# Turning the rows of a routed expert layer: TensorE transposes exchanged for quarter-row gathers and VectorE block transposes

## The chip, the cores and the metric

The kernel runs on one core of a Trainium2 chip. The metric is the device time of one execution in microseconds (us); three runs of the kernel before are given by their median and their ends. A profile of one execution lies beside them. Five engines run side by side, each with its own instruction stream, and meet only at semaphores: TensorE (PE, its weight loads as PEld), VectorE (DVE), ScalarE (ACT), GpSimd (POOL) and SyncE (SP), which issues most of the DMAs.

## The reference, cut

Three layers follow each other: a retention-like attention, a dense layer with a gate, and a layer of eight experts of which each token uses one. The change lies in the last.

```python
def _moe2_ref(x, w_gate, w_local, w1, w2):
    B, S, D = x.shape                        # 2, 768, 512
    logits = np.einsum('bsd,de->bse', x, w_gate)
    ...
            e = fresh_e if s == 0 or local_gate[b, s] < 0.5 else prev_e
            p = softmax(logits[b, s])
            h = np.maximum(x[b, s] @ w1[e], 0.0)     # w1: 8 x 512 x 1024
            out[b, s] = p[e] * (h @ w2[e])           # w2: 8 x 1024 x 512
```

## The kernel before

**The front of the kernel** (some 200 us) does attention, then the dense layer with its convolution and gate. It ends with the rows of x, 12 tiles of 128 tokens by 512 channels. Each tile is copied from PSUM to `x2n` and stored to HBM as `x2_rows`. The last tile is computed in two halves of 256 columns (`x2_half`, PE). Meanwhile the router works out which expert each token uses, and a table `gidx`: for block g of at most 128 tokens of one expert, column g holds the token number for each of the 128 partitions. `sidx` and `pslot` hold the same for the way back.

**The expert phase** runs over blocks (here 17, numbered 0 to 16), expert by expert; an expert has as many blocks as its tokens need. From the trace the experts 0 to 7 have 2, 5, 1, 3, 2, 2, 1 and 1. For each block:

- POOL gathers the 128 rows of x from HBM into `xg` (one indirect DMA of 128 rows of 2 KB, `gather`, L453). `xg_free` says that `xg` may be overwritten.
- PE turns the rows with four 128x128 transposes into the PSUM bank `psXT` (`turn_x`, L1236), since the channels must lie on the partitions. ACT copies the result to `xT[:, 0]`, rounded (`x_hi`, L638), and DVE subtracts to get the low part `xT[:, 1]` (`x_lo`, L921). Each product of the kernel is made of three: high by low, low by high, high by high (`three`, lines 996, 997, 998), each 512 columns in the expert phase.
- First layer: 4 channel groups by 2 halves of the 1024 hidden columns, three products each (`w1_part`), 24 products. ACT applies the relu to each half (`relu`, L632).
- PE turns each half of the relu's result by four transposes (`turn_h`, L1262), ACT makes the high part (`h_hi`, L643), DVE the low part (`h_lo`, L929).
- Second layer: 8 groups of three products (`w2_part`), 24 products.
- ACT scales the result of the block *before* out of PSUM into `os_` (`evac_before`, L650) at the start of a step, and POOL scatters it to the output (`scatter_before`, L463).

The order is written out by hand. One block is a `step` on each engine. PE's step is: first layer's half 0 (12 products), 6 of half 1, `turn_h(g, 0)`, 6 more, `turn_x(g + 1)`, 3 products of the second layer, `turn_h(g, 1)`, 21 more. ACT's is: evac, relu 0, h_hi 0, relu 1, x_hi of the next block, h_hi 1. DVE's is: h_lo 0, x_lo of the next block, h_lo 1. 

**Weights.** Each expert's weights (two times 2 MB) are loaded raw by SP and split into high parts by ACT (`weights_hi`, L584, eight pieces of 128x1024) and low parts by DVE (`weights_lo`, L916). These pieces stand between steps: two after the first step of an expert, and at the end of its last block two more and then three of the expert after next; one stands within the first step, behind relu 0. An expert with a single block has the two, the two and the three in one run of seven. So ACT's queue at the end of an expert reads: h_hi 1, the casts, evac, relu 0 of the next expert's first block. A DMA of SP for the next weights waits for the low parts that free the raw buffer.

**The start of the expert phase** differs: block 0 takes its rows partly from `xg` (`first_rows`, L1178) and partly by products of the last two tiles with one-hot matrices (`last_rows`, L1168), all into `psX0`, in between the products of `x2_half` and the first expert's. Block 1 is gathered once the last tile is stored (L502), and turned by `turn_x(1)`.

Of the kernel before, what the change touches and what calls it, by code (L numbers as in the profile page):

```python
# [47 lines left out]
WPE = 8  # L48
KEEP_ABOVE = -1.5 * 2.0 ** -23
# [14 lines left out]
C_END = C_ONE + 1  # L64
# [7 lines left out]
def constants():  # L72
# [27 lines left out]
    c[:, C_ONE] = 1.0  # L100
    first = np.zeros((P, C_FIRST))
# [7 lines left out]
def build(nc, qkv, w_in, conv_w, w_out, w_out_t, w_gl, w_exp, decay_c, const_c, first_c, out):  # L109
# [37 lines left out]
    hs = at("hs", [P, FF], F32, 140)  # L147
    os_ = at("os", [P, DM], F32, 194)
# [36 lines left out]
    idr = top("idr", [BE, BE], F32R)  # L185
    warm = top("warm", [P, 512], BF16)
    gidx = top("gidx", [P, NTAB], F32)
# [4 lines left out]
    gnow = top("gnow", [P, 1], U32)  # L192
# [3 lines left out]
    ident = con[:, C_ID:C_ID + P]  # L196
    out_rows = out.rearrange("b s d -> (b s) d")

    ctx = ExitStack()
    with ctx:  # L200
# [75 lines left out]
        gathered, rows_known = sem("gathered"), sem("rows_known")  # L276
# [22 lines left out]
        psP1, psHT, psXT, psO = bank(0, 2), bank(2, 2), bank(4), bank(5)  # L299

# [22 lines left out]
        def _(sp):  # L323
# [47 lines left out]
            for n in range(2):  # L371
                h = slice(DM // 2 * n, DM // 2 * n + DM // 2)
                sp.wait_ge(x2_out, TT + n)
                sp.dma_start(x2_rows[T - P:T, h], x2n[:, (TT - 1) % 3, h]).then_inc(x2_stored[(TT - 1) % 3], 16)
# [31 lines left out]
        def _(pool):  # L406
# [79 lines left out]
            nc.gpsimd.tensor_copy(gnow[:], gidx[:, 0:1]).then_inc(g_copied, 1)  # L486
# [10 lines left out]
            nc.gpsimd.tensor_copy(gnow[:], gidx[:, 1:2]).then_inc(g_copied, 1)  # L497
# [9 lines left out]
            gather(2)  # L507
# [21 lines left out]
            pool.wait_ge(gathered, 16 * end + 32)  # L529
# [4 lines left out]
        def _(act):  # L534
# [117 lines left out]
            def step(g):  # L652
# [5 lines left out]
                x_hi(g + 1)  # L658
                h_hi(g, 1)

            def first_step(g, e, slot):
# [7 lines left out]
                x_hi(g + 1)  # L669
                h_hi(g, 1)  # L670

# [719 lines left out]
```

## Time and profile before

| | us |
|---|---|
| median of 3 runs (418.65 to 418.81) | 418.81 |
| the profiled execution, device time | 419.02 |
| its span, first to last instruction | 416.9 |
| PE busy | 405.5 (97%) |
| DVE busy | 228.8 (55%) |
| ACT busy | 209.7 (50%) |
| POOL busy | 105.1 (25%) |
| expert phase, from the first product of block 0 to the last of block 16 | 199.19 to 409.41 |

The profiled execution is 2.1 us longer than its span, and 0.21 us over the median. In a timeline a row gives the start and the duration of an instruction, or of several that were merged (x4). Durations overlap: the next instruction of an engine can start before the one ahead has ended, so what an instruction costs its engine is the distance between starts, which the prediction calls its *slot*. A product of 512 columns is shown as 0.39 us and has a slot of 0.23 us. Plain products of 4-byte floats (not the rounded kind) are two records each; a transpose is one.

### The profile page before, as it was taken

How to read it: one execution, taken by the hardware profiler on the slowest of the kernel's cores; microseconds unless marked ns; L12 is line 12 of the kernel's file. 1: busy time of each engine (PE TensorE's matmuls, PEld its weight loads, DVE VectorE, ACT ScalarE, POOL GpSimd, SP SyncE). 2: the span in 40 equal slices, each digit the busy share in tenths (PEclk: the TensorE clock that was granted, in tenths of full speed). 3: DMA queues.
4: the chain of work that ended last, by engine and by line, in shares of the span. 5: the costliest groups of instructions: out<-in, count | busy, mean ns of one | idle time of the engine just before them, and what ended most of it. 6: DMA issues, size and time to landing. Idle time of an engine off the chain costs nothing.

```text
span 416.9 us, 7057 instructions
## 1 busy us (share of the span) xinstructions
PE 405.5 (97%) x2597; PEld 342.1 (82%) x2598; DVE 228.8 (55%) x293; ACT 209.7 (50%) x293; POOL 105.1 (25%) x104
## 2 busy tenths in 40 slices
PE   7999999999999999999999999999999999999992
PEld 3888799887889987879788888888888888888881
DVE  4788739973004879477376511106961273655640
ACT  2334678670214865380557423327852563747640
POOL 3344873000000000026622212213232222322320
PEclk9999999999999999999999999999999999999998
DMA  8999900000520007753474711015691173572500
GB/s 291 406 412 415 396 6 2 0 2 0 201 91 12 2 0 314 292 192 109 169 290 150 328 50 50 26 50 201 269 416 54 44 307 155 181 291 64 222 17 25
DMA packets 16152, 67.74 MB, mean 162 GB/s; under 512 B 2623, under 2 KB 4159, under 8 KB 11776
## 3 DMA queue, kind: packets, MB, share of 16 engines
q1 hardware_dynamic: 12928, 58.87, 35.9%
q0 software_dynamic: 2912, 8.13, 5.7%
q10 hardware_dynamic: 288, 0.41, 0.3%
q8 instruction: 16, 0.26, 0.2%
q14 instruction: 8, 0.07, 0.0%
HBM read 58.49 MB, written 10.22 MB: 165 GB/s over the span
## 4 chain that ended last, share of the span: by engine, by line
PE 92%; DMA 5%; SPq 1%; ACT 1%; issue 0%; POOL 0%; DVE 0%; POOLq 0%; ACTq 0%
PE ps L996 26%; PE ps L998 25%; PE ps L997 25%; DMA kv<-qkv 5%; PE ps L1262 4%; PE ps L1236 2%; PE ps L1047 2%; PE ps L1044 2%; PE ps L1026 1%; PE ps L1093 1%; PE ps L1010 1%; PE ps L1072 0%; PE ps L1168 0%; PE ps L1102 0%; PE ps L1159 0%
## 5 line engine op out<-in xcount | busy, mean ns | idle before, releaser
L929 DVE TENSOR_TENSOR hT<-ps,hT 128x512 fp32r<-128x512 f32 x34 | 23.5, 691 | 88.5 <-ACT hT L643 88.5
L916 DVE TENSOR_TENSOR wx<-raw_w,wx 128x1024 fp32r<-128x1024 f32 x56 | 65.1, 1218 | 2.8 <-ACT wx L584 1.6
L996 PE MATMUL ps<-wx,hT 128*128 128x512 f32 x136 | 56.1, 413 | 0.3 <-issue 0.3
L584 ACT CAST wx<-raw_w 128x1024 fp32r<-128x1024 f32 x56 | 55.0, 1049 | 0.0
L996 PE MATMUL ps<-wx,xT 128*128 128x512 f32 x136 | 54.7, 402 | 0.2 <-DVE xT L952 0.2
L998 PE MATMUL ps<-wx,xT 128*128 128x512 f32 x136 | 53.2, 391 | 0.0
L998 PE MATMUL ps<-wx,hT 128*128 128x512 f32 x136 | 53.1, 391 | 0.0
L997 PE MATMUL ps<-wx,xT 128*128 128x512 f32 x136 | 53.0, 390 | 0.0
L997 PE MATMUL ps<-wx,hT 128*128 128x512 f32 x136 | 53.0, 390 | 0.0
L996 PE MATMUL ps<-x,win 128*128 128x384 f32 x128 | 43.2, 337 | 0.0
L998 PE MATMUL ps<-x,win 128*128 128x384 f32 x128 | 42.8, 334 | 0.0
L997 PE MATMUL ps<-x,win 128*128 128x384 f32 x128 | 42.8, 334 | 0.0
L632 ACT ACTIVATE hs<-ps 128x512 f32<-128x512 f32 x34 | 20.3, 597 | 39.9 <-PE ps L998 39.8
L996 PE MATMUL ps<-wout,hg 128*128 128x512 f32 (+1 forms) x104 | 39.9, 384 | 0.0
L784 DVE SCALAR_TENSOR_TENSOR cv<-hpad,cvw,cv 128x768 f32<-128x768 f32 x16 | 18.5, 1154 | 39.0 <-ACT cv L600 39.0
L997 PE MATMUL ps<-wout,hg 128*128 128x512 f32 (+1 forms) x104 | 38.9, 374 | 0.0
L998 PE MATMUL ps<-wout,hg 128*128 128x512 f32 (+1 forms) x104 | 38.9, 374 | 0.0
L463 POOL DMA_INDIRECT out<-os,snow x16 | 18.9, 1182 | 70.2 <-ACT os L650 70.2
L643 ACT CAST hT<-ps 128x512 fp32r<-128x512 f32 x34 | 19.9, 586 | 23.2 <-PE ps L1262 23.2
L477 POOL TENSOR_TENSOR bk<-ge 128x240 f32<-128x240 f32 x1 | 0.6, 587 | 118.3 <-DVE ge L877 118.3
L998 PEld LDWEIGHTS ps<-wx,hT 128*128 128x128 f32 x136 | 25.5, 188 | 5.6
L998 PEld LDWEIGHTS ps<-wx,xT 128*128 128x128 f32 x136 | 25.5, 188 | 5.5
(162 smaller groups left out, 760.0 us busy)
## 6 DMA issues: line engine op xcount, KB each, us to landing
raw_w<-w_exp SPq DMA_DIRECT2D x28, 1024.0 KB, 4.7
qk<-qkv SPq DMA_DIRECT2D x7, 768.0 KB, 9.7
raw_first<-w_exp SPq DMA_DIRECT2D x4, 1024.0 KB, 8.0
kv<-qkv SPq DMA_DIRECT2D x4, 768.0 KB, 11.5
x_rows<-x2n SPq DMA_DIRECT2D x11, 256.0 KB, 2.8
kv<-qkv SPq DMA_DIRECT2D x7, 384.0 KB, 10.2
x_early<-x2n SPq DMA_DIRECT2D x10, 256.0 KB, 2.3
win_raw<-w_in SPq DMA_DIRECT2D x4, 512.0 KB, 12.2
```

The lines of the kernel that those rows point to most:

```text
L463: nc.gpsimd.indirect_dma_start(out_rows, bass.IndirectOffsetOnAxis(snow[:, 0:1], 0), os_[:], None, bounds_check=T - 1, oob_is_err=False).t ...
L584: nc.scalar.copy(wx[:, slot, 0, c], raw).then_inc(wx_hi[w], 1)
L632: nc.scalar.activation(hs[:, 512 * a:512 * a + 512], psP1[:, 512 * a:512 * a + 512], ACT.Relu).then_inc(h_done, 1)
L643: nc.scalar.copy(hT[:, 0, 4 * a:4 * a + 4, :].rearrange("p k t -> p (k t)"), psHT[:, 512 * a:512 * a + 512]).then_inc(hT_hi, 1)
L784: nc.vector.scalar_tensor_tensor(c[:], hp[:, 0:S], cvw[:, f, 0:1], c[:], ALU.mult, ALU.add).then_inc(tap0, 1)
L916: nc.vector.tensor_tensor(wx[:, slot, 1, c], raw, wx[:, slot, 0, c].bitcast(F32), ALU.subtract).then_inc(w2_lo_dve if w else w1_lo_dve, 1)
L929: nc.vector.tensor_tensor(lo, psHT[:, 512 * a:512 * a + 512], hi.bitcast(F32), ALU.subtract).then_inc(hT_done, 1)
L996: mm(o, lh, rl, start=first, stop=False)
L997: mm(o, ll, rh, start=False, stop=False)
L998: return mm(o, lh, rh, start=False, stop=last)
L1044: mm(y[D * h:D * h + D, ys], state[i % 2][:, h, :, c - 1], qs[j][:, cs], start=True, stop=False, skip_group_check=True)
L1262: last = nc.tensor.transpose(psHT[:, P * k:P * k + P], hs[:, P * k:P * k + P], ident)
```

## The change

1. From block 2 on, the rows are gathered by four indirect DMAs of 128 quarter rows (512 bytes) each, `gather_quarters`. Partition 32a + t' receives in column block q the quarter a of the row of token 32q + t'. The row numbers come from a table `gidx4`, which is made once of `gidx`: DVE masks it (`gmask`), PE spreads it by four small products (`spread`), DVE scales it.
2. `turn_x` moves from PE to DVE: one transpose instruction, which turns each block of 32x32 by itself, from `xg` to a new tile `xF` in SBUF. It stands behind h_lo 1. `x_hi` and `x_lo` read `xF` instead of `psXT` and stand behind h_hi 1 and h_lo 1.
3. The channels of x then lie on the partitions in another order, 128a + 32k + i at partition 32a + i of group k. The first layer's weights are laid out likewise by the host (`quarters`). So blocks 0 and 1, which are still turned by PE, need the same order: each transpose or one-hot product of 128 columns becomes four plain products of 32 columns, 16 in place of 4 (`first_rows`, `last_rows`, `turn_x(gathered, 32)`). The halves of the last tile become the even and odd 64-column pieces of each quarter (`column_half`), in the products, the copy and the store, whose runs shrink from 1 KB to 256 bytes.
4. `turn_h` moves on PE to five products behind the end of the half whose relu it turns, inside a group of three products.
5. POOL's step has the gather of block g + 1 first and the scatter second; before it had the scatter, then the gather of block g + 2.

```diff
@@ gpsimd @@
-            def gather(g):
+            def gather_quarters(g):
 
                 pool.wait_ge(xg_free, g + 1)
-                nc.gpsimd.tensor_copy(gnow[:], gidx[:, bass.ds(g, 1)]).then_inc(g_copied, 1)
+                nc.gpsimd.tensor_copy(gnow[:], gidx4[:, bass.ds(g, 1), :].rearrange("p n q -> p (n q)")
+                                      ).then_inc(g_copied, 1)
                 pool.wait_ge(g_copied, g + 1)
                 pool.sem_inc(rows_known, 1)
-                nc.gpsimd.indirect_dma_start(
-                    xg[:], None, x2_rows, bass.IndirectOffsetOnAxis(gnow[:, 0:1], 0)).then_inc(gathered, 16)
+                for q in range(NQ):
+                    nc.gpsimd.indirect_dma_start(
+                        xg[:, P * q:P * q + P], None, x2_quarters,
+                        bass.IndirectOffsetOnAxis(gnow[:, q:q + 1], 0)).then_inc(quartered, 16)
...
             def step(g):
 
+                gather_quarters(g + 1)
                 scatter_before(g)
-                pool.wait_ge(gathered, 16 * g + 32)
-                gather(g + 2)
@@ scalar @@
-            def x_hi(g):
+            def x_hi(g, source):
 
                 act.wait_ge(xg_free, g + 2)
-                nc.scalar.copy(xT[:, 0].rearrange("p k t -> p (k t)"), psXT).then_inc(xT_hi, 1)
+                nc.scalar.copy(xT[:, 0].rearrange("p k t -> p (k t)"), source).then_inc(xT_hi, 1)
...
                 relu(g, 1)
-                x_hi(g + 1)
                 h_hi(g, 1)
+                x_hi(g + 1, xF[:].rearrange("p k t -> p (k t)"))
@@ vector @@
+            def turn_x(g, waited):
+
+                dve.wait_ge(quartered, waited)
+                nc.vector.transpose(xF[:].rearrange("p k (q t) -> p k q t", q=NQ),
+                                    xg[:].rearrange("p (q k i) -> p k q i", q=NQ, k=KD)).then_inc(xg_free, 1)
...
                 h_lo(g, 0)
-                x_lo(g + 1)
                 h_lo(g, 1)
+                turn_x(g + 1, 64 * g)
+                x_lo(g + 1, xF[:].rearrange("p k t -> p (k t)"))
@@ tensor @@
                 for k in range(KD):
-                    last = nc.tensor.transpose(psX0[:, k, :], xg[:, P * k:P * k + P], ident)
+                    for q in range(NQ):
+                        last = mm(psX0[TR * q:TR * q + TR, k, :], xg[:, P * q + TR * k:P * q + TR * k + TR], ident,
+                                  start=True, stop=True)
...
                 w1_part(1, 0, slot)
-                w1_part(1, 1, slot)
-                turn_h(g, 0)
+                w1_part(1, 1, slot, lambda: turn_h(g, 0))
                 w1_part(1, 2, slot)
                 w1_part(1, 3, slot)
-                turn_x(g + 1)
-                second_layer(g, e, slot)
+                second_layer(g, e, slot, False)
```

**TensorE, one step of the expert phase**, from the first `turn_h` to the second layer (hs is the relu's result, xg the gathered rows). Before:

```order
L1262 MATMUL ps<-con,hs 128x128 [waits h_done]
L1262 MATMUL ps<-con,hs 128x128 x3
L996 MATMUL ps<-wx,xT 128x512
L997 MATMUL ps<-wx,xT 128x512
L998 MATMUL ps<-wx,xT 128x512
L996 MATMUL ps<-wx,xT 128x512
L997 MATMUL ps<-wx,xT 128x512
L998 MATMUL ps<-wx,xT 128x512
L1234 ISA
L1236 MATMUL ps<-con,xg 128x128 [waits gathered]
L1236 MATMUL ps<-con,xg 128x128 x3
L996 MATMUL ps<-wx,hT 128x512 [waits w2_lo_dve,hT_done,o_done]
```

and after (the lines 1032, 1033 and 1036 are the three products, 1305 the turn of the relu's result):

```order
L1305 MATMUL ps<-con,hs 128x128 [waits h_done]
L1305 MATMUL ps<-con,hs 128x128 x3
L1036 MATMUL ps<-wx,xT 128x512
L1032 MATMUL ps<-wx,xT 128x512
L1033 MATMUL ps<-wx,xT 128x512
L1036 MATMUL ps<-wx,xT 128x512
L1032 MATMUL ps<-wx,xT 128x512
L1033 MATMUL ps<-wx,xT 128x512
L1036 MATMUL ps<-wx,xT 128x512
L1032 MATMUL ps<-wx,hT 128x512 [waits w2_lo_dve,hT_done,o_done]
```

The four transposes of the rows are gone, and seven products in place of six stand between the turn and the second layer.

**ScalarE, the last block of an expert** and what follows it. Before:

```order
L632 ACTIVATE hs<-ps 128x512 [waits p1_done]
L637 REGISTER_ALU
L638 CAST xT<-ps 128x512 [waits xg_free]
L643 CAST hT<-ps 128x512 [waits ht_tr]
L318 REGISTER_ALU
L318 COMPARE_AND_BRANCH
L317 UNCONDITIONAL_BRANCH
L584 CAST wx<-raw_w_97 128x1024 [waits raw_w2_in1]
L584 CAST wx<-raw_w_97 128x1024
L699 REGISTER_ALU
L584 CAST wx<-raw_w_0_95 128x1024 [waits raw_w1_in00,p1_done]
L584 CAST wx<-raw_w_0_95 128x1024
```

After:

```order
L653 ACTIVATE hs<-ps 128x512 [waits p1_done]
L664 CAST hT<-ps 128x512 [waits ht_tr]
L658 REGISTER_ALU
L659 CAST xT<-xF 128x512 [waits xg_free]
L337 REGISTER_ALU
L337 COMPARE_AND_BRANCH
L336 UNCONDITIONAL_BRANCH
L605 CAST wx<-raw_w_98 128x1024 [waits raw_w2_in1]
L605 CAST wx<-raw_w_98 128x1024
L720 REGISTER_ALU
L605 CAST wx<-raw_w_0_96 128x1024 [waits raw_w1_in00,p1_done]
L605 CAST wx<-raw_w_0_96 128x1024
```

The copy of the rows' high part, with its wait for `xg_free`, now stands directly ahead of the weight casts.

**VectorE, the same place.** After (before: hT, xT, hT, without the transpose):

```order
L956 TENSOR_TENSOR hT<-ps,hT 128x512 [waits hT_hi]
L942 REGISTER_ALU
L943 STREAM_TRANSPOSE xF<-xg 128x512 [waits quartered]
L947 REGISTER_ALU
L948 TENSOR_TENSOR xT<-xF,xT 128x512 [waits xT_hi]
```

It is the transpose that raises `xg_free`, behind the low part of the relu's second half.

## Rows read from the trace of the kernel before

**Rows 1.** The page: busy time of PE, and the chain by engine.
```profile
PE 405.5 (97%) x2597; PEld 342.1 (82%) x2598; DVE 228.8 (55%) x293; ACT 209.7 (50%) x293; POOL 105.1 (25%) x104
...
PE 92%; DMA 5%; SPq 1%; ACT 1%; issue 0%; POOL 0%; DVE 0%; POOLq 0%; ACTq 0%
```
**Rows 2.** Timeline of PE, step of block 6: start, duration, engine, line, operation.
```profile
279.87 0.39 PE L998 MATMUL ps<-wx,xT 128*128 128x512 f32 x1
280.10 0.60 PE L1236 MATMUL ps<-con,xg 128*128 128x128 f32 x4
280.46 0.48 PE L996 MATMUL ps<-wx,hT 128*128 128x512 f32 x1
280.77 0.39 PE L997 MATMUL ps<-wx,hT 128*128 128x512 f32 x1
...
281.23 0.60 PE L1262 MATMUL ps<-con,hs 128*128 128x128 f32 x4
```
**Rows 3.** Timeline of ACT, end of expert 1 (block 6 is its last).
```profile
281.87 0.59 ACT L643 CAST hT<-ps 128x512 fp32r<-128x512 f32 x1 [0.49 <-PE ps L1262]
282.35 4.85 ACT L584 CAST wx<-raw_w 128x1024 fp32r<-128x1024 f32 x5
287.11 0.68 ACT L650 ACTIVATE os<-ps,pslot 128x512 f32<-128x512 f32 x1
```
**Rows 4.** Timeline of ACT, end of expert 2, which has one block.
```profile
294.64 6.75 ACT L584 CAST wx<-raw_w 128x1024 fp32r<-128x1024 f32 x7
...
301.96 0.59 ACT L632 ACTIVATE hs<-ps 128x512 f32<-128x512 f32 x1
```
**Rows 5.** Groups by line: count, busy us, mean ns, idle before.
```profile
L1236 PE MATMUL ps<-con,xg 128*128 128x128 f32 x68 | 10.2, 272 | 0.0
```
**Rows 6.** Timeline of DVE: the low part of block 6's second half.
```profile
282.49 0.69 DVE L929 TENSOR_TENSOR hT<-ps,hT 128x512 fp32r<-128x512 f32 x1 [0.39 <-ACT hT L643]
```
**Rows 7.** Groups by line: a fill and a subtraction on DVE.
```profile
L890 DVE MEMSET xg<- 128x512 f32 x1 | 0.5, 485 | 0.1
...
L916 DVE TENSOR_TENSOR wx<-raw_w,wx 128x1024 fp32r<-128x1024 f32 x56 | 65.1, 1218 | 2.8 <-ACT wx L584 1.6 <-issue 1.3
```
**Rows 8.** Timeline of PE: the first turn of blocks 7 and 8.
```profile
290.54 0.60 PE L1262 MATMUL ps<-con,hs 128*128 128x128 f32 x4
...
302.83 0.60 PE L1262 MATMUL ps<-con,hs 128*128 128x128 f32 x4
```
**Rows 9.** Timeline of PE: eight plain products of 32 columns, as 16 records.
```profile
79.54 1.50 PE L1093 MATMUL ps<-cv,w2g 128*32 128x384 f32 x16
80.96 0.44 PE L996 MATMUL ps<-x,win 128*128 128x384 f32 x1
```
**Rows 10.** Timeline of PE: ten plain products of 64 columns, as 20 records.
```profile
43.73 0.80 PE L1010 MATMUL ps<-kv 128*64 128x64 f32 x20
44.36 0.45 PE L1044 MATMUL ps<-qs,state 128*64 128x128 f32 x4
```
**Rows 11.** Timeline of PE: the rows of block 0, and the turn of block 1.
```profile
195.97 0.60 PE L1178 MATMUL ps<-con,xg 128*128 128x128 f32 x4
196.40 1.06 PE L1168 MATMUL ps<-oh,x2n 128*128 128x128 f32 x8
197.22 0.36 PE L996 MATMUL ps<-wout,hg 128*128 128x256 f32 x1
...
205.94 0.60 PE L1236 MATMUL ps<-con,xg 128*128 128x128 f32 x4
206.85 0.47 PE L996 MATMUL ps<-wx,hT 128*128 128x512 f32 x1 [0.31 <-issue]
```
**Rows 12.** Groups by line: the gather on POOL.
```profile
L453 POOL DMA_INDIRECT xg<-x_rows,gnow x17 | 16.9, 994 | 13.8 <-POOL gnow L450 13.8
```
**Rows 13.** Timeline of POOL: a scatter beside weight loads, and the copy that waited for it.
```profile
303.00 1.66 POOL L463 DMA_INDIRECT out<-os,snow  x1 [6.01 <-ACT os L650]
...
310.63 0.18 POOL L459 CAST snow<-sidx 128x1 uint32 x1 [2.88 <-DMA out<-os,snow]
```

More of the change, by code:

```diff
@@ L63 @@
 C_ONE = C_OFF + BE
-C_END = C_ONE + 1
+C_FOLD = C_ONE + 1
+C_QUAD = C_FOLD + TR
+C_QUARTER = C_QUAD + NQ
+C_END = C_QUARTER + 1
 C_GC = H
@@ L506, in _ @@
             pool.wait_ge(gathered, 32)
-            gather(2)
+            pool.wait_ge(g_quarters, 1)
             def expert(e):
@@ L682, in _ @@
             relu(0, 1)
-            x_hi(1)
+            x_hi(1, psXT)
             h_hi(0, 1)
@@ L942, in first_step @@
                     weights_lo(0, e, slot, (3,))
-                x_lo(g + 1)
                 h_lo(g, 1)
+                turn_x(g + 1, 64 * g)
+                x_lo(g + 1, xF[:].rearrange("p k t -> p (k t)"))
             dve.wait_ge(tables, 1)
@@ L992, in _, with three @@
             warm_up(7, bank(7))
-            def three(o, lh, ll, rh, rl, first, last):
+            def three(o, lh, ll, rh, rl, first, last, amid=None):
                 mm(o, lh, rl, start=first, stop=False)
                 mm(o, ll, rh, start=False, stop=False)
+                if amid:
+                    amid()
                 return mm(o, lh, rh, start=False, stop=last)
@@ L1114, in x2_half @@
                 ts = slice(S - P, S)
-                ws = slice(DM * k + DM // 2 * n, DM * k + DM // 2 * n + DM // 2)
-                last = three(psXh[n], hg[:, 0, k, ts], hg[:, 1, k, ts], wout[:, 0, ws], wout[:, 1, ws],
+                wh, wl = (column_half(wout[:, w, DM * k:DM * k + DM], n) for w in range(2))
+                last = three(psXh[n].rearrange("t (q c) -> t q c", q=NQ), hg[:, 0, k, ts], hg[:, 1, k, ts], wh, wl,
                              k == 0, k == KF - 1)
@@ L1177, in first_rows @@
                 for k in range(KD):
-                    last = nc.tensor.transpose(psX0[:, k, :], xg[:, P * k:P * k + P], ident)
+                    for q in range(NQ):
+                        last = mm(psX0[TR * q:TR * q + TR, k, :], xg[:, P * q + TR * k:P * q + TR * k + TR], ident,
+                                  start=True, stop=True)
                 last.then_inc(xg_free, 1)
@@ L1232, in _, with turn_x @@
                                 inverse()
-            def turn_x(g):
-                pe.wait_ge(gathered, 16 * g + 16)
+            def turn_x(arrived, waited):
+                pe.wait_ge(arrived, waited)
                 for k in range(KD):
-                    last = nc.tensor.transpose(psXT[:, P * k:P * k + P], xg[:, P * k:P * k + P], ident)
+                    for q in range(NQ):
+                        last = mm(psXT[TR * q:TR * q + TR, P * k:P * k + P],
+                                  xg[:, P * q + TR * k:P * q + TR * k + TR], ident, start=True, stop=True)
                 last.then_inc(xg_free, 1)
@@ L1294, in second_layer @@
                         pe.wait_ge(w2_lo_dve, 4 * e + 4)
-                    w2_part(k, slot)
+                    w2_part(k, slot, (lambda: turn_h(g, 1)) if k == 1 and not early else None)
             def step(g, e, slot):
@@ L1304, in step, with spread @@
                 w1_part(1, 0, slot)
-                w1_part(1, 1, slot)
-                turn_h(g, 0)
+                w1_part(1, 1, slot, lambda: turn_h(g, 0))
                 w1_part(1, 2, slot)
                 w1_part(1, 3, slot)
-                turn_x(g + 1)
-                second_layer(g, e, slot)
+                second_layer(g, e, slot, False)
+            def spread():
+                pe.wait_ge(g_masked, 1)
+                for a in range(NQ):
+                    last = mm(psSpread[TR * a:TR * a + TR, :], con[:, C_FOLD:C_FOLD + TR],
+                              gmask[:].rearrange("p q n -> p (q n)"), start=True, stop=True)
+                last.then_inc(g_spread, 1)
             pe.wait_ge(x2_out, TT - 3)
@@ L1323, in _ @@
             first_w1()
-            turn_x(1)
+            turn_x(gathered, 32)
+            spread()
             pe.wait_ge(o_done, 1)
```

68 lines of the change are left out of this document (46 added, 22 removed).

## Prediction

> **What bounds the kernel now.** I read the page first, then the timelines of PE, ACT, DVE and POOL over the expert phase. PE is busy for 97% of the span, and 92% of the chain that ended last is PE's [rows 1]. So whatever leaves PE is gained, unless something that PE waits for comes late in its place. In the expert phase a product starts every 0.23 us, and nothing stands between the products but the turns [rows 2]. The other engines have room on average (50 to 55%), but not everywhere: behind the last block of an expert ACT runs five weight casts, and hands over without a pause to the evacuation of the block before and the next relu [rows 3]; in the expert with one block it runs seven [rows 4]. There the margin of ACT is what counts.
>
> **What is removed.** The four transposes of the rows start at 280.10, the product behind them at 280.46, the next at 280.77. From 279.87 to 280.77 are 0.90 us, where two products alone take 0.45: one turn costs PE 0.445 us [rows 2]. There are 17 turns, 68 transposes [rows 5]; that of block 1 stays. 16 x 0.445 = **7.1 us less**.
>
> **What the move does to ACT's queue.** Let T be the start of the second h_hi (281.87 in block 6). Now the casts start at T + 0.48, at 282.35 [rows 3]. After the change:
> - DVE starts the low part of the half at T + 0.62 [rows 6]. Its next instruction can start 0.61 later (a subtraction of 0.69, overlapped by 0.08), so the transpose starts at T + 1.23.
> - The trace has no transpose on DVE. Above, a subtraction of 1024 columns takes 1.22 us; below, a fill of the same 512 columns 0.485 us [rows 7]. I take 0.69, what a subtraction of as many columns takes [rows 6], since both bring in one 4-byte stream that is new to DVE per result. It ends at T + 1.92.
> - ACT's x_hi starts 0.04 later, at T + 1.96, and takes a slot of some 0.52. The casts start at T + 2.48: **2.0 us later than now** (1.8 to 2.5 with the ends).
>
> In an expert's last block this is not hidden. The evacuation moves from 287.11 [rows 3] to 289.1, the relu behind it to 289.7, and its end to 290.3. PE wants to turn that half at 290.54 [rows 8], less 0.445 for the turn that is gone, less 0.23 since it turns one product earlier: 289.87. With 0.06 from the relu's end to the transpose **PE waits 0.48 us**. This comes five times (experts 0, 1, 3, 4, 5): 2.4 us. In expert 2 the relu is already served by a full ACT at 301.96 [rows 4]; it moves to 303.96, ends at 304.56, and PE wants to turn at 302.83 - 0.67 = 302.16 [rows 8]: **2.5 us**, once. Expert 6 has four casts and a pause of 0.6 us ahead of its evacuation, so nothing is lost.
>
> **The relu's turns.** From the first turn to the second layer PE has 0.36 + 0.31 + 6 x 0.23 = 2.05 us, 0.1 to 0.2 less than now. From that turn to the end of h_lo pass 0.64, 0.62 and 0.69 us, 1.95, and 0.1 to PE. That just holds (0.64 is 281.23 to 281.87 [rows 2, 3], 0.62 and 0.69 are [rows 6]); I put 0.05 us on each of the ten steps without a cast in between, and 0.16 on the six where a cast stands ahead of h_hi: 1.5 us.
>
> **What is added on PE at the start.** Blocks 0 and 1 are turned by plain products of 32 columns. Plain products of 32 columns run side by side on four column groups: eight of them with 384 columns take 79.54 to 80.96, 1.42 us or 0.18 each [rows 9], which is less than the 0.205 that a plain product of 128 by 128 takes (four in 196.40 to 197.22 [rows 11]), although each has three times the columns. The price of one record when the stream is short is not in that row. Bounds: a third of that row's 0.089 us, 0.030; and the whole, 0.089. Nearest are the ten products of 64 columns, 20 records in 0.63 us, **0.0315** [rows 10], which I take.
> - `first_rows` with the first `last_rows`: now 195.97 to 197.22, 1.25 us [rows 11]; then 64 records, 2.0 us, and an allowance of 0.25 for the change of shape (a product loses 0.08 behind a turn [rows 2]): +1.0.
> - The two other pieces of `last_rows`, two products each, become 16 records each: 0.5 + 0.3 against 0.45: +0.35 each.
> - `turn_x(1)` and `spread`: 40 records, 1.26 + 0.15 us from 205.94, so 207.35 in place of 206.85, where PE today waits 0.3 us anyway [rows 11]: +0.55.
> - Sum: **+2.25 us** (2.1 with the lower bound, 10 with the upper).
>
> Here the Trainium skill speaks against the change. The row shows four transposes in 0.43 us (195.97 to 196.40) and four plain products of the same size in 0.82 [rows 11]. The page Perfetto Trace Analysis, Transposes, asks that logical transposes use the transpose, not a standard matmul; the trace agrees with that. The page TensorEngine Tiling (Array Packing), Theoretical Speedup, gives up to four times for 32 columns, and [rows 9] bear it out. By the first rule alone this part would cost what the third rival has, by both together some 2 us.
>
> **What lies beside other work.** POOL's step now holds four gathers of 0.99 us [rows 12] for one; with a scatter and two copies that is 6 to 8 us of a step of 11.9. The rows for the next block must be in `xg` at the next transpose, some 12 us after the last. `gmask`, `spread` and the scaling hide behind block 0's waits on DVE. The store of the last tile in runs of 256 bytes may land up to 0.5 us later; its gather has as much room before 205.94. SP only waits for what it did. x_lo ends at T + 3.2; the next step starts at T + 4.2, so this is covered as long as the transpose is under 1.6 us.
>
> **Sum against the profiled execution:** 419.02 - 7.1 + 2.4 + 2.5 + 1.5 + 2.25 = 420.6. The median of the runs is 0.21 below that execution: **420.4 us**, slower by 0.4%. A difference under 0.2% can't be told from none.
>
> **Rivals.**
> 1. *The gain is kept (faster).* All the loss on ACT hangs on the 2.0 us. If the casts start less than 1.5 us later, the relu behind five casts is in time, and what is lost is 2.0 us in expert 2 and 0.5 in the steps: 419.02 - 7.1 + 2.25 + 2.5 - 0.2 = **416.5**. It decides below T + 2.0 for the start of the casts. For it: DVE is idle for 45% of the span, and every link of the chain is a sum of overlaps that I read off. Against it: two instructions of DVE and one of ACT now stand where one stood. 20%.
> 2. *A quick transpose (no difference).* If it moves like the fill, 0.485 us [rows 7], 0.2 us fall away at six places, 1.2 us in all: **419.2**. 15%.
> 3. *Quarter products one after another.* If the column groups did not run side by side, 16 products of 0.205 us stand where four transposes took 0.43: about +5.5, +1.2, +1.2 and +2.7: some 10.5 us for 2.25, **428.7**. Against it: [rows 9]. 3%.
> 4. *Gathers late.* A scatter issued at 303.00 beside the weight loads had ended on POOL at 304.66, and the copy that waited for its landing ran at 310.63: 6 us [rows 13]. The gathers start on POOL at about T + 3.0, beside the low parts of the weights, where the scatter took 1.66 instead of 1.0 us. If each takes 1.66 and 0.8 us of handing over, the last is issued at T + 12.8 and lands at T + 18.8, for a transpose due at T + 13.6. The slack in front of the next step is 1 us. With half of that lateness, 2.6 us, behind the five runs of casts: 1.6 at the three experts of several blocks that follow, 2.6 at the two of one, 10 us more than 420.4, **430.4**. Against it: the plain gather takes 0.99 us in all 17 cases [rows 12], and only the last blocks of experts meet new loads. 12%.
>
> The forecast itself has 50%: 419.7 to 422.5, for a transpose of 0.6 to 0.9 us and a start between 1.5 and 3.5 us.
>
> **The numbers.** The likeliest is 420.4. The range takes in the first rival but its lower end, the second, and leaves out most of the third and fourth: 416.0 to 425.0. Faster by over 0.2% (under 418.0): the first rival and a little of the second, 0.22. Within 0.2% (to 419.65): most of the second and a little of the forecast, 0.18. Slower: 0.60.
>
> **What would show each step.** In the profile after, PE has no turn of the rows behind block 1. A group of 16 transposes on DVE of about 0.69 us, and x_hi on ACT about 1.96 us behind h_hi's start. Waits of PE for the relu: five of 0.5 us, one of 2.5 us. Around 196 and 206 the merged rows of 32-column products, 64 and 32 records, in 2.0 and 1.0 us. The four gathers on POOL in 4 us each step, and no wait of DVE for a DMA. It would be wrong if PE shows no wait for the relu (first rival), if DVE waits for the gathers (fourth), or if the record of a quarter product stands far from 0.03 us.

## The result, and the profile after

The changed kernel takes **431.75 us** (median of 4 runs, 431.42 to 431.99) for 418.73 (418.6 to 418.81) of the kernel before: 1.031 times the time, 95% interval 1.029 to 1.033. The prediction was 420.4 with a range to 425.0. The direction was right; of the 13 us it had 1.6.

| us | before | after |
|---|---|---|
| span | 416.9 | 429.5 |
| PE busy | 405.5 (97%) | 407.7 (95%) |
| start of block 1's step | 212.84 | 213.97 |
| its 16 steps, blocks 1 to 16 | 196.57 | 204.21 |
| end of the last product to the end of the span | 7.49 | 11.32 |

So the 12.6 us of the span lie in three places: 1.1 at the start, 7.6 in the steps, 3.8 behind the last product. The page of the kernel after, beside [rows 1] and [rows 12]:

```profile
PE 407.7 (95%) x2645; PEld 334.3 (78%) x2646; DVE 239.3 (56%) x311; ACT 210.8 (49%) x293; POOL 157.8 (37%) x150
...
PEclk9999999999999999999999999999899999999995
...
L474 POOL DMA_INDIRECT xg<-x_rows,gnow x64 | 79.6, 1243 | 27.8 <-issue 14.3
```

PE is busy for longer, although 64 transposes are gone, and the row of the clock has a dip that the kernel before has not. A gather takes 1.24 us on POOL in the mean, where [rows 12] have 0.99, and there are 64 of them.

**Behind the last product.** The last rows of POOL's timeline (start, duration), before and after:

```profile
411.14 1.02 POOL L526 DMA_INDIRECT out<-os,snow  x1 [5.29 <-ACT os L650]
```
```profile
419.91 0.99 POOL L547 DMA_INDIRECT out<-os,snow  x1 [4.88 <-ACT os L671]
```

From the end of this last scatter to the end of the span pass 416.9 - 412.16 = 4.74 us before, and 429.5 - 420.90 = **8.60 us** after. No busy instruction of any engine stands there. The text calls this the *close*.

**The steps.** From one step's first product to the next, by PE's timeline (of block 16 to the end of its last product):

| block | 1 | 2 | 3 to 6 | 7 | 8 | 9, 10 | 11 | 12 | 13 | 14 | 15 | 16 |
|---|---|---|---|---|---|---|---|---|---|---|---|---|
| before | 12.27 | 12.28 | 12.26 to 12.27 | 12.30 | 12.29 | 12.26, 12.27 | 12.29 | 12.27 | 12.29 | 12.27 | 12.29 | 12.43 |
| after | 11.98 | 12.87 | 12.01 to 12.07 | 12.78 | **16.41** | 12.03 | **14.01** | 12.10 | **14.95** | 12.14 | 12.66 | 12.14 |

Blocks 2, 7, 8, 11, 13 and 15 are the first of an expert. A plain step has gained 0.25 us, not 0.445. Block 8 has lost 4.1. PE's timeline there:

```profile
303.42 0.39 PE L1033 MATMUL ps<-wx,xT 128*128 128x512 f32 x1
306.41 0.66 PE L1305 MATMUL ps<-con,hs 128*128 128x128 f32 x4 [2.60 <-ACT hs L653]
...
307.60 0.43 PE L1036 MATMUL ps<-wx,xT 128*128 128x512 f32 x1
307.83 0.62 PE L1032 MATMUL ps<-wx,xT 128*128 128x512 f32 x1
308.25 0.63 PE L1033 MATMUL ps<-wx,xT 128*128 128x512 f32 x1
...
310.81 0.59 PE L1033 MATMUL ps<-wx,hT 128*128 128x512 f32 x1
```

The turn starts 2.99 us behind the product ahead of it, 2.76 more than a slot. Then, from 307.83, a slot is 0.43 us for 3.4 us: PE's granted clock is at half there, 1.2 for 2.4 GHz, behind the only wait of that length. Eight slots at 0.43 are 1.6 us on top. ACT's timeline shows why the relu was late; it answers to [rows 4]:

```profile
295.37 0.59 ACT L664 CAST hT<-ps 128x512 fp32r<-128x512 f32 x1 [1.31 <-PE ps L1305]
298.03 0.62 ACT L659 CAST xT<-xF 128x512 fp32r<-128x512 f32 x1 [2.07 <-DVE xF L943]
298.56 6.73 ACT L605 CAST wx<-raw_w 128x1024 fp32r<-128x1024 f32 x7
...
305.77 0.58 ACT L653 ACTIVATE hs<-ps 128x512 f32<-128x512 f32 x1
```

The casts start 3.19 us behind the second h_hi, where it was 0.48. Here 0.60 us of it is a wait of DVE for rows: after block 6, where the rows were there, it is 2.49. Blocks 12 and 14 wait for their rows. DVE's waits for the gathers are a group of their own now (in total, times, longest), and the chain for block 14 reads as follows on POOL, DVE and PE:

```profile
DVE xF L943 <- DMA xg<-x_rows,gnow: 6.1, 4, 2.9
```
```profile
365.15 1.08 POOL L474 DMA_INDIRECT xg<-x_rows,gnow  x1 [0.80 <-POOL gnow L469]
366.53 1.13 POOL L474 DMA_INDIRECT xg<-x_rows,gnow  x1 [0.30 <-issue]
367.97 1.97 POOL L474 DMA_INDIRECT xg<-x_rows,gnow  x1 [0.31 <-issue]
370.24 1.97 POOL L474 DMA_INDIRECT xg<-x_rows,gnow  x1 [0.30 <-ACT os L671]
```
```profile
378.91 0.71 DVE L943 STREAM_TRANSPOSE xF<-xg 128x512 f32<-128x512 f32 x1 [2.87 <-DMA xg<-x_rows,gnow]
```

The four gathers take 7.06 us of POOL, two of them 1.97 each. Of the 64, 15 take 1.88 to 1.97, and each of these has a low part of the weights on DVE beside it, but the first two of this block (1.08, 1.13) have one too, so the low parts alone are not shown to be the cause. The last is issued by 372.21, and DVE gets the rows at 378.91, 6.7 us later; between the two the DMA engines are 100% busy; the next step's first product starts 2.5 us behind the one ahead of it. The transpose itself takes 0.71 us, what the prediction had (0.69).

### The profile page after: what moved, and what is told of

The parts are those of the page before. It is cut to its first block and busy times, and to the rows that moved or that the text cites. A ratio compares the mean times of both kernels' runs of the same rounds, so it can differ in the third digit from the quotient of the medians.

```text
span 429.5 us, 7184 instructions
## 1 busy us (share of the span) xinstructions
PE 407.7 (95%) x2645; PEld 334.3 (78%) x2646; DVE 239.3 (56%) x311; ACT 210.8 (49%) x293; POOL 157.8 (37%) x150
## 5 line engine op out<-in xcount | busy, mean ns | idle before, releaser
L474 POOL DMA_INDIRECT xg<-x_rows,gnow x64 | 79.6, 1243 | 27.8 <-issue 14.3
L1032 PE MATMUL ps<-wx,hT 128*128 128x512 f32 x136 | 56.0, 412 | 0.3
L1036 PE MATMUL ps<-wx,hT 128*128 128x512 f32 x136 | 55.0, 404 | 0.0
L1033 PE MATMUL ps<-wx,hT 128*128 128x512 f32 x136 | 53.8, 395 | 0.0
```

The lines of the kernel that those rows point to most:

```text
L474: nc.gpsimd.indirect_dma_start(xg[:, P * q:P * q + P], None, x2_quarters, bass.IndirectOffsetOnAxis(gnow[:, q:q + 1], 0)).then_inc(quarter ...
L1032: mm(o, lh, rl, start=first, stop=False)
L1033: mm(o, ll, rh, start=False, stop=False)
L1036: return mm(o, lh, rh, start=False, stop=last)
```

## The experiments

Each kernel was timed against the kernel before on the same chip in three rounds; the ratio is its time over that kernel's. "Turn" is the transposing of the rows. Steps, waits and closes are those of the one execution that was profiled; it was the slowest of four in e2 (434.59), e3 (433.86) and e12 (413.75) and the fastest in e10 (430.51), so these do not add up to the medians.

**e1: one gather for four.** In the changed kernel (with it go the copy of the row numbers and the counts that DVE waits for):

```diff
-                for q in range(NQ):
-                    nc.gpsimd.indirect_dma_start(
-                        xg[:, P * q:P * q + P], None, x2_quarters,
-                        bass.IndirectOffsetOnAxis(gnow[:, q:q + 1], 0)).then_inc(quartered, 16)
+                nc.gpsimd.indirect_dma_start(
+                    xg[:], None, x2_rows, bass.IndirectOffsetOnAxis(gnow[:, 0:1], 0)).then_inc(quartered, 16)
```

> The changed kernel with one gather of 128 whole rows where it has four of quarter rows, in all 16 steps; the rows then lie otherwise in xg, so what is computed from block 2 on is not the reference's. Theory A: each indirect DMA costs twice, once where the rows come late (PE waits 1.35 and 2.27 us, at the ends of blocks 11 and 13, 3.6 us in all) and once after the last scatter, where the program closes 8.6 us behind the last indirect DMA for 4.74 before; 48 more of them, 0.08 us each, are 3.8 us. Then no wait of DVE for the rows, a close of 4.8 us, and 431.75 - 3.6 - 3.8 = 424.3 us. Rival B: the rows are late because the weight loads are in front of them, whatever the number of gathers, and the close belongs to something else that the change added: 431 to 432 us. Only the close with the number: 427.9; only the lateness: 428.1.

Measured: **422.35 us** (421.59 to 422.94), ratio 1.008 (1.006 to 1.010). So three more gathers a step cost 9.4 us, more than both parts of theory A together (7.4), and all that the change lost but 3.5. The last row of POOL's timeline gives the close:

```profile
415.06 1.00 POOL L544 DMA_INDIRECT out<-os,snow  x1 [7.07 <-ACT os L668]
```

420.7 - 416.06 = 4.64 us, for 8.60. DVE no longer waits for rows, and the steps sum to 199.24 us for 204.21: 5.0 less, where only the 3.6 at blocks 11 and 13 were expected. Block 8 takes 15.73 for 16.41, since in the changed kernel late rows had pushed its casts too (0.60 us of DVE's waits lie there), and the plain steps take 11.96 to 12.03, 0.28 us less than before in the mean. The wait of block 8 for its relu stays, and so does the fall of the clock behind it:

```profile
295.15 0.58 ACT L661 CAST hT<-ps 128x512 fp32r<-128x512 f32 x1 [1.30 <-PE ps L1302]
297.63 6.74 ACT L602 CAST wx<-raw_w 128x1024 fp32r<-128x1024 f32 x7
```
```profile
305.49 0.66 PE L1302 MATMUL ps<-con,hs 128*128 128x128 f32 x4 [1.90 <-ACT hs L650]
```

Here the casts start 2.48 us behind the second h_hi, and the turn is 2.06 us late (2.29 from the product ahead, less a slot).

**e2: four gathers in the kernel before.** The kernel before, with `gnow` holding 4 x row + q, and the four quarters going to the columns where they were:

```diff
-                nc.gpsimd.indirect_dma_start(
-                    xg[:], None, x2_rows, bass.IndirectOffsetOnAxis(gnow[:, 0:1], 0)).then_inc(gathered, 16)
+                for q in range(4):
+                    nc.gpsimd.indirect_dma_start(
+                        xg[:, P * q:P * q + P], None, x2_quarters,
+                        bass.IndirectOffsetOnAxis(gnow[:, q:q + 1], 0)).then_inc(quartered, 16)
```

> The kernel before, with the same four quarter gathers for one, its turn left on TensorE and its layout as it was (quarter q of row t goes to columns 128q of the same partition, so the result is the same). Theory A: the close grows from 4.74 to 8.6 us, 422.6 us, and rows that come late add up to 3.6 more where weights are loaded, since PE turns them some 3 us earlier in the step than DVE does: 422.5 to 426.5. Rival B: under 419.7, since POOL has room for four gathers and the close belongs to something else.

Measured: **431.93 us** (431.19 to 434.59), ratio 1.031 (1.029 to 1.033). That is the time of the whole change, from this one part of it, above what theory A gave. PE waits for rows in six steps, the group of its waits (in total, times, longest):

```profile
PE ps L1250 <- DMA xg<-x_rows,gnow: 8.8, 6, 2.4
```

The last row of POOL's timeline:

```profile
422.26 1.02 POOL L534 DMA_INDIRECT out<-os,snow  x1 [1.53 <-ACT os L658]
```

a close of 432.2 - 423.28 = 8.92 us. Behind the longest of these waits the clock fell here too (the step of block 13 took 16.36 us).

**e3: the transpose between the halves.** The changed kernel with the order of the kernel before on DVE and ACT:

```diff
                 h_lo(g, 0)
-                h_lo(g, 1)
                 turn_x(g + 1, 64 * g)
+                h_lo(g, 1)
...
-                h_hi(g, 1)
                 x_hi(g + 1, xF[:].rearrange("p k t -> p (k t)"))
+                h_hi(g, 1)
```

> The changed kernel with DVE's transpose between h_lo 0 and h_lo 1, and x_hi ahead of h_hi 1 on ACT, the order of the kernel before; nothing else. Theory R: behind the last block of an expert the casts start 2.0 us too late, and that makes the excess of the steps 2, 7, 8, 11, 13 and 15 over 12.02 us, 0.85 + 0.76 + 4.39 + 0.6 + 0.65 + 0.64 = 7.9 us. With the casts 2.0 us earlier step 8 loses its wait of 2.76 us but for 0.8, and the slow products behind it (1.6 us), the others their 0.6 each: 431.75 - 6 = 425.7 us. Rival: the transpose waits for late rows as before and now holds h_lo 1 up behind it, so that the waits for rows (3.6 us) come back as waits for hT, 1 to 3 us more: 427 to 429. If the casts' start were not the cause: 431 or more.

Measured: **431.35 us** (430.75 to 433.86), ratio 1.030 (1.028 to 1.031): no gain. The casts do start earlier, and block 8's step is 1.7 us shorter (14.70). But the rival described the rest, and was too small: the steps of blocks 1 and 2 are 14.04 and 16.18, 5.4 us longer than in the changed kernel. DVE waits for rows 9.0 us, h_lo 1 is held up behind the transpose, and PE waits for it:

```profile
DVE xF L943 <- DMA xg<-x_rows,gnow: 9.0, 6, 2.7
```
```profile
PE ps L1032 <- DVE hT L956: 8.3, 6, 2.6
```

So the casts' start is not refuted as a cause; it is hidden as long as the rows are late. e6 tests it with rows in time.

**e4: the kernel before without its turn.** PE keeps the wait for the gather and the release of `xg`:

```diff
-                turn_x(g + 1)
+                pe.wait_ge(gathered, 16 * g + 32)
+                pe.sem_inc(xg_free, 1)
                 second_layer(g, e, slot)
```

> The kernel before, with PE's turn of the rows left out from block 2 on (x_hi and x_lo split what lay in the bank from block 1, so the blocks' results are not the reference's); gathers, waits and everything else stay. The prediction's first term: 16 x 0.445 = 7.1 us less, 411.6 us. Rival: a step without the turn is as in the changed kernel 12.02 for 12.27 us, because the second layer then waits for the turned relu, and only 16 x 0.25 = 4.0 us are gained: 414.7 us.

Measured: **417.79 us** (417.48 to 418.19), ratio 0.997 (0.996 to 0.998). Both were too hopeful: 64 transposes less are 1.0 us less. A plain step takes 12.13 for 12.27, and one with a cast behind relu 0 takes 12.28 to 12.31, as before (12.69 in block 8). PE, where the turn stood, in such a step:

```profile
230.56 0.40 PE L998 MATMUL ps<-wx,xT 128*128 128x512 f32 x1
231.14 0.49 PE L996 MATMUL ps<-wx,hT 128*128 128x512 f32 x1 [0.19 <-DVE hT L929]
```

From start to start are 0.58 us, and 0.45 in a plain step, where a slot is 0.23. In the kernel before the same two products stand 0.59 apart in every step, with the turn between them. So the turn filled a wait for h_lo. The second half of the second layer has no such wait in e4: the product that first reads its low part starts a slot behind the one ahead. (The text of e5 has 0.2 us at each half, which is wrong for the second.)

**e5: e4 with the low part read later.**

```diff
...
+                for n, c in enumerate(cs):
+                    mm(psO, hT[:, 0, k + n, :], wx[:, slot, 1, c], start=(k + n == 0), stop=False)
+                if lows:
+                    lows()
+                mm(psO, hT[:, 1, k, :], wx[:, slot, 0, cs[0]], start=False, stop=False)
+                mm(psO, hT[:, 0, k, :], wx[:, slot, 0, cs[0]], start=False, stop=False)
+                mm(psO, hT[:, 1, k + 1, :], wx[:, slot, 0, cs[1]], start=False, stop=False)
+                if amid:
+                    amid()
...
```

`lows` is the wait for `hT_done` (k = 0 and 4), ahead of the pair stands one for `hT_hi`, and `amid` is `turn_h(g, 1)`.

> The kernel of e4 (before, PE's turn of the rows left out, so not the reference's result), and PE's second layer in another order: the high-by-low products of two channel groups come first and wait for the high part of hT alone; the products that read its low part stand two products later; the second half is turned five products behind its relu's half. Nothing else. Theory W: the turn stood where PE would else wait for h_lo; in e4 only 0.14 us of its 0.445 us a step came out, the rest came back as 0.2 us in front of each half of the second layer. With two products in front of that wait a step takes 12.27 - 0.445 = 11.83 us for 12.13 in e4: 417.8 - 16 x 0.30 = 413.0 us. Rival: the turn is worth no more than 0.14 us whatever waits behind it, since products and transposes overlap: 417 to 418 us.

Measured: **412.80 us** (412.75 to 413.06), ratio 0.986 (0.984 to 0.988), and steps of 11.84 to 11.87 (12.93 in block 8, where PE waits 0.86 us for the relu behind seven casts). Theory W gave 413.0 and 11.83. Two products of cover are worth 5.0 us, but only where the turn is gone:

**e9: the same order in the kernel before, whole** (the control).

> The control for e5: the kernel before, whole, with the second layer in the order of e5 and with PE's turn of the rows left in. Theory W: with the turn in place PE does not wait for h_lo (no product in the steps starts late), so the order gives nothing: 418.2 to 419.0 us, steps of 12.27. Rival: the order is worth its 4.9 us by itself: 413.9 us.

Measured: **419.67 us** (419.08 to 420.86), ratio 1.002 (1.001 to 1.003): nothing gained, a little lost (steps of 12.28 to 12.31, and 12.71 in block 8).

**e10: the same order in the changed kernel, whole.**

> The changed kernel, whole, with the second layer in the order of e5 and nothing else. By the steps of e6 its plain steps go from 12.02 to 11.85 us: 16 x 0.17 = 2.7 us less, 429.0 us. Rival: with each step shorter the rows come later by as much at the blocks that wait for them (11 and 13), and the casts likewise, so only the ten plain steps gain, 1.7 us: 430.0 us.

Measured: **432.43 us** (430.51 to 434.38), ratio 1.034 (1.031 to 1.037), no better than the changed kernel. Plain steps do take 11.84 to 11.97 for 11.98 to 12.14, but blocks 2 and 7 now take 13.01 and 13.66 for 12.87 and 12.78: what PE gains it mostly waits for rows. DVE's waits for them, and PE's for the low part of the rows (6.1 and 3.3 us in the changed kernel):

```profile
DVE xF L943 <- DMA xg<-x_rows,gnow: 8.1, 4, 3.1
```
```profile
PE ps L1032 <- DVE xT L948: 5.4, 4, 2.4
```

That is the rival's mechanism.

**e6: rows in time, the order of e3, the second layer of e5.** The three edits above in one kernel.

> The changed kernel with three edits: one gather of whole rows for the four (as in e1, so the result from block 2 on is not the reference's), DVE's transpose and x_hi in the order of e3, and the second layer of e5. Theories: with rows that are there in time, the order of e3 takes away the excess of the steps behind the casts (e1: 0.69 + 0.74 + 3.73 + 0.68 + 0.67 + 0.68 = 7.2 us over 12.0) but for some 1.5; the order of the second layer takes 0.18 us from each of 16 steps, 2.9 us: 422.35 - 5.7 - 2.9 = 413.8 us, faster than before. Rival: the casts' start was not what made those waits (e3 gained nothing as a whole): about 419.5 us.

Measured: **414.62 us** (414.26 to 414.80), ratio 0.990 (0.988 to 0.992). The 7.7 us against e1 are those that theory R and W gave (8.6). The steps of blocks 2, 11, 13 and 15 take 11.88 to 11.90, where e1 had 12.67 to 12.69, block 8 12.52 for 15.73, and the clock does not fall. The two orders were changed at once, so their shares are not measured apart; but in e10, with the second layer's order alone and late rows, block 8 still took 16.40. So both theories fit once the rows are in time.

**e12: e6 with the start of the kernel before.** `first_rows`, `last_rows` and `turn_x(1)` again by instructions of 128 columns, contiguous halves, no spread table.

> The kernel of e6 with the start as it was before: blocks 0 and 1 turned by instructions of 128 columns, the last tile in contiguous halves, no spread table (what is computed from block 2 on is not the reference's, as in e6). Against e6 it prices the start alone. By the traces step 1 began at 214.21 us in e6 for 212.84 before, so 1.3 us less than e6: 413.3 us. By the prediction's sum the start was +2.25: 412.4 us. Below e5 (412.8) it cannot come by more than 0.5, since there PE does the same work; if the transposes on DVE cost the steps anything, it stays above e5.

Measured: **413.01 us** (412.83 to 413.75), ratio 0.986 (0.984 to 0.987). The start costs 414.62 - 413.01 = 1.6 us by the medians; by the profiled executions step 1 begins 0.9 us earlier (213.31 for 214.21). And 413.0 is e5's time: with DVE's transposes in the steps PE does no worse than with no turn at all (16 steps of 190.94 us in e12, 190.81 in e5).

**e7: e6 with channel 4p + k at partition p of group k.**

```diff
-            return a.rearrange("t (q n c) -> t n q c", q=NQ, n=2)[:, n]
+            return a.rearrange("t (p n c) -> t n p c", n=2, c=2)[:, n]
```

> The kernel of e6 with another order of the channels on the partitions: 4p + k at partition p of group k for 128a + 32k + i. A group of 128 columns is then one stride of four, and blocks 0 and 1 are turned by four instructions of 128 columns where the changed kernel has sixteen of 32; the last tile's rows are stored in runs of 1 KB again, both halves once the second is there. Theory: this takes back the start, where step 1 begins at 213.97 us for 212.84 before: 1.1 us less than e6, 412.7 us. Rival: products of x2_half, the copy and DVE's transpose with a stride cost more than that, or the later store holds the gather of block 1 back (POOL already waits 4.7 us for it): the same as e6 or up to 2 us more.

Measured: **421.89 us** (421.69 to 422.08), ratio 1.007 (1.006 to 1.009): 7.3 us worse than e6, beyond the rival. The products of `x2_half`, in e6 and then here:

```profile
192.15 0.28 PE L1029 MATMUL ps<-wout,hg 128*128 128x256 f32 x1
192.27 0.28 PE L1030 MATMUL ps<-wout,hg 128*128 128x256 f32 x1
```
```profile
195.03 0.40 PE L1038 MATMUL ps<-wout,hg 128*128 128x256 f32 x1
195.26 0.42 PE L1034 MATMUL ps<-wout,hg 128*128 128x256 f32 x1
```

A product of 256 columns that it reads in pairs, two of every four, has a slot of 0.23 us for 0.12 with runs of 64: 48 of them are 5.3 us, and the first expert's product starts at 205.24 for 199.87. The 16 steps are 2.2 us longer in sum than in e6, nearly all of it in the first steps of the experts (0.33 to 0.45 each). DVE's transpose, reading every fourth column, takes 1.09 us:

```profile
L945 DVE STREAM_TRANSPOSE xF<-xg 128x512 f32<-128x512 f32 x16 | 17.4, 1090 | 0.0
```

**e8: the kernel before with two gathers of half rows.** As e2, with `range(2)`, 256 columns each.

> The kernel before with two gathers of half rows a step in place of one (16 more indirect DMAs in all; e2 had 48 more). If the close of the program grows by 0.08 us with each indirect DMA (4.74 us behind the last one before and in e1, 8.6 in the changed kernel), it is 6.0 us here. If it has to do with the kind of table or with anything else that comes with the quarters once, it is 8.6 or 4.74. Rows: two gathers are issued in 2.3 us a step for 5.4, so no block waits, or one by under 1 us. Together 420.1 us; 418.8 if the close does not grow; 422.6 if it grows at once.

Measured: **420.28 us** (419.88 to 421.32), ratio 1.0045 (1.003 to 1.006), no wait for rows, and a close of 417.8 - 411.67 = 6.13 us:

```profile
410.65 1.02 POOL L534 DMA_INDIRECT out<-os,snow  x1 [4.06 <-ACT os L658]
```

| kernel | indirect DMAs | close, us |
|---|---|---|
| e1 | 35 | 4.64 |
| before | 36 | 4.74 |
| e11 (below) | 37 | 4.87 |
| e8 | 53 | 6.13 |
| after | 83 | 8.60 |
| e2 | 87 | 8.92 |

(8.92 - 4.74) / 51, (8.60 - 4.74) / 47 and (6.13 - 4.74) / 17 all give **0.082 us for each indirect DMA** of the program.

**e11: another way for the rows.** One gather of whole rows a step into a new tile `xr`; ACT sends it to a table in HBM and the quarters back; order and second layer as in e6.

```diff
+            def rows_out(g):
+                for q in range(NQ):
+                    act.dma_start(x2_order[bass.ds(g, 1), :, P * q:P * q + P].rearrange("o (a t) n -> t (o a) n", a=NQ),
+                                  xr[TR * q:TR * q + TR, :].rearrange("t (a n) -> t a n", a=NQ)).then_inc(ordered, 16)
+            def rows_in(g):
+                act.dma_start(xg[:], x2_order[bass.ds(g, 1)].rearrange("o t n -> (o t) n")).then_inc(quartered, 16)
```

> A whole kernel in the order of e6 whose rows come in another way: one gather of whole rows a step (POOL) into a tile of its own, four plain DMAs from there into a table in HBM in which the quarters lie as DVE needs them, and one plain DMA of 128 rows back into xg, all five issued by ACT's queue; three steps lie between a gather and its transpose. No spread table. Theory: rows are never late, 37 indirect DMAs leave the close at 4.8 us, so the time is that of e6, 414.6 us, plus what five DMA issues a step cost ACT; if an issue is 0.05 to 0.1 us, 414.6 to 416.0 us. Rival: an issue holds ACT for 0.47 us as the first ones of the program did, 2.4 us a step; then the casts behind an expert's last block push the relu back as in the changed kernel, 1 to 3 us at each of six experts: 420 to 428 us.

Measured: **446.07 us** (445.45 to 447.93), ratio 1.066 (1.063 to 1.069). The rival was right about the issue, and too small about the rest. ACT's timeline at the end of expert 2:

```profile
315.15 0.59 ACT L656 ACTIVATE hs<-ps 128x512 f32<-128x512 f32 x1
...
323.76 0.59 ACT L677 CAST hT<-ps 128x512 fp32r<-128x512 f32 x1 [7.09 <-DMA xr<-x_rows,gnow]
323.91 1.78 ACTq L667 DMA_DIRECT2D x_order<-xr  x4
```

Four issues hold ACT's queue for 1.8 us, 0.45 each, and I had put the wait for the gather in front of a h_hi, where PE stands behind it: 6.5 us in block 8, 6.7 in block 0, and the clock was at half for some 7 and 10 us, from within each wait on. No version that brings every quarter to its place beat the kernel before.

## Why the prediction was wrong

Against the profiled execution the prediction had +1.6 us, the span shows +12.6. Three of its steps failed: the close was left out, the rows were taken to be in time, and the wait for hT was put too small. By the parts:

- **"That just holds", and 1.5 us for hT: mis-sized.** I read the turn's price from the distance of starts, 0.445 us, and took 7.1 us as gain "unless something that PE waits for comes late in its place". Something does: the chain from the relu's turn over h_hi to h_lo (2.05 us by the prediction's own rows) was about as long as what PE has in front of the second layer, and the turn of the rows was part of that. e4: left out alone, it is worth 1.0 us of 7.1. With `turn_h` a product earlier and the rows in time (e1) a plain step gains 0.28, 4.5 us over 16 steps: the wait for hT costs 0.165 a step, 2.6 us in all, where the prediction has 0.05 on each step, 0.8 (the rest of its 1.5 is 0.11 more on six of them, counted below). That it is this wait is shown by e10, which changes the changed kernel in the second layer's order alone: its plain steps take 11.84, and 12.27 - 11.84 = 0.43 is the turn's price. e5 and e9 show the same on the kernel before.
- **The casts start at T + 2.48: right.** After block 6, T is 282.69, and h_lo, the transpose, x_hi and the casts start at T + 0.62, 1.23, 1.97 and 2.49 (283.31, 283.92, 284.66, 285.18):

```profile
282.69 0.59 ACT L664 CAST hT<-ps 128x512 fp32r<-128x512 f32 x1 [1.06 <-PE ps L1305]
284.66 0.62 ACT L659 CAST xT<-xF 128x512 fp32r<-128x512 f32 x1 [1.38 <-DVE xF L943]
285.18 4.85 ACT L605 CAST wx<-raw_w 128x1024 fp32r<-128x1024 f32 x5
```

  The five waits of 0.48 are 0.35 for the relu and 0.2 for hT behind it, near enough. The 2.5 us of expert 2 were 2.76 with rows that were 0.60 us late, and 2.06 with rows in time (e1). A clock that falls behind such a wait was not in the sum: 1.6 us. In e1 the experts' first steps are 7.2 us over 12.0; the prediction has 2.4 + 2.5 and six times 0.11 for hT there, 5.6. The difference is about what the clock cost.
- **The start, +2.25: too large.** The profile has +1.1, e12 1.6. From the first turn of block 0's rows to step 1 pass 213.97 - 195.61 = 18.36 us, before 212.84 - 195.97 = 16.87: 1.5 us more, and 0.36 were made up ahead of it in that execution. The record of a quarter product is 0.028 us (32 in 195.61 to 196.51) where 0.0315 were taken, and the allowances on top were larger than needed.
- **"Gathers late", a rival at 12%: this happened, with its mechanism.** 1.97 us for a gather beside the low parts (1.66 were put), 6.7 us to the landing (6), and DVE waits at four of the five experts named (blocks 2, 7, 11 and 13; not 15), PE at two. Its price, 10 us, was too high by itself: PE waited 3.6 us at blocks 11 and 13, and the steps lost 5.0 by e1. The row of the plain gather [rows 12] was the wrong evidence against it. It is of gathers one at a time; four in a row leave 0.3 us between them and 0.8 behind the copy, so that in an expert's last blocks the third and fourth run beside low parts, and the last lands under the weight loads. e1 has the same loads and no wait: it is the split into four.
- **The close, 3.8 us: not in the sum at all**, in neither direction. The prediction asked where the gathers lie on POOL and not what is left of them at the end.

In a sum: 1.8 + 1.6 - 1.1 + 5.0 + 3.8 = 11.1 for the 11.0 us that were missing (the terms: the wait for hT, the experts' ends with the clock, the start, late rows, the close). The direction came out right, but two terms that the sum left out, late rows and the close, make 8.8 of the 12.6 us. Of the 13 us of the medians 9.4 hang on three more gathers a step, as e1 shows, and e2 from the other side. The move off TensorE by itself would be worth 5.9 us (e12 against its kernel before, 418.92), if the rows came in one gather and the order were mended. That is a bound and no kernel: the block transpose needs the quarters, and how to bring them without four gathers or e11's detour stays open.

The prediction cited the Trainium skill, Perfetto Trace Analysis, Transposes, that a logical transpose should not be a standard matmul. Sixteen quarter products in 0.90 us for the four transposes' 0.43 agree with it. The Trainium skill's page TensorEngine Tiling (Array Packing), Theoretical Speedup, which gives up to four times for 32 columns, was borne out too: 0.90 us are 3.6 times less than the 3.3 us that sixteen products one after another would take (16 x 0.205, an estimate from [rows 11]).

## What to carry to other kernels

An instruction on a busy engine is worth what is left when it is gone and its neighbours have moved up: look at the chain that ends behind it, and measure with the instruction left out (here 1.0 of 7.1 us). Before such a move, put the products that need only the early half of an input in front of the wait for the other half; that was 5 us, and nothing as long as the old instruction stood there. Splitting a gather in four is not hidden by an idle engine: count its issue beside the busiest stretch, its landing behind the loads, and its share in the program's close.

## What the runs showed of the hardware

- Each indirect DMA adds 0.082 us to the time between the last one and the end of the program (35 to 87 of them, table above). The trace has there a drain record on POOL which the views leave out: 3.09 us before, 4.48 in e8, 6.93 after, 7.26 in e2, the same slope.
- Indirect DMAs in a row start 0.30 us after the end of the one before. A gather of quarter rows takes 0.94 to 1.14 us, or 1.88 to 1.97 (15 of 64, after); in the changed kernel the long ones all have a low part of the weights on DVE beside them, but not all beside one are long.
- PE's granted clock fell from 2.4 to 1.2 GHz for 3.4 us behind waits of 2.76 us (after, block 8), 2.6 (e2), 2.8 (e3), 2.9 (e10) and 2.06 (e1), and for longer with waits of 6.9 and 6.7 (e11). Behind 2.27 (after, behind block 13), 2.10 (e2, block 11) and 2.6 (e10, behind block 13) it did not, so the length of the wait alone does not decide. In e1 the mean clock of two executions was 0.990 and 0.991 (422.9 and 422.8 us) and of the other two 0.997 (421.6 and 421.9). The stretches of the wait and of the slow products in block 8, after (length, busy us of PE, PEld, DVE, ACT and POOL, then the granted clock, DMA share, GB/s):

```profile
303.80:306.40 2.60, 0.01 (x1) 0.00 (x0) 2.60 (x3) 2.60 (x5) 2.29 (x3) 1.00 0.45 104
307.70:311.10 3.40, 3.40 (x10) 2.57 (x9) 1.82 (x2) 0.67 (x2) 0.87 (x1) 0.52 1.00 422
```

- A product of 256 4-byte columns whose moving operand is read in runs of two, two of every four, has a slot of 0.23 us (e7); in runs of 64 it has 0.12 (e6), as with contiguous columns (before). DVE's transpose of 128x512 4-byte elements takes 0.70 us, 1.09 with a stride of four.
- A plain DMA issued from ACT's queue in the middle of a step holds it for 0.45 us (e11, four in 1.78), as the first ones of the program did (0.41 and 0.47).
